# First layer: a third of the tokens in direct chunks, two thirds by seven block products in place of eight

**Profile.** How to read it: one execution, slowest core, us unless ns; L and a number is a source line. 1 busy time by engine, 2 the same in 40 slices (tenths; PEclk the granted TensorE clock), 3 DMA queues, 4 the chain that set the end, 5 groups by cost and what they waited for, 6 DMA issues and landing times.

```text
span 952.6 us, 15241 instructions
## 1 busy us (share of the span) xinstructions
PE 937.4 (98%) x5224; PEld 851.0 (89%) x5224; DVE 631.1 (66%) x1155; ACT 469.8 (49%) x898; POOL 493.9 (52%) x402
## 2 busy tenths in 40 slices
PE   7999999999999999999999998999999999999998
PEld 5888888887888888888888898999999999999998
DVE  6876667857668655776865557775677665655555
ACT  4763345434444433533322337565766657565642
POOL 2444334635545455453332256867576766666551
PEclk9999999999999999999999999999999999999999
DMA  7622332243332222232122222213123212232211
GB/s 209 203 90 62 112 125 78 81 132 96 111 105 82 98 99 97 70 106 60 55 59 63 66 68 66 80 53 88 49 84 122 77 65 69 67 133 66 66 45 66
DMA packets 44656, 83.96 MB, mean 88 GB/s; under 512 B 5056, under 2 KB 6976, under 8 KB 44608
## 3 DMA queue, kind: packets, MB, share of 16 engines
q1 hardware_dynamic: 44176, 82.95, 27.9%
q10 hardware_dynamic: 432, 0.43, 0.1%
HBM read 78.64 MB, written 4.72 MB: 88 GB/s over the span
## 4 chain that ended last, share of the span: by engine, by line
PE 92%; DVE 2%; DMA 2%; ACT 1%; POOL 1%; issue 1%; SPq 1%; ACTq 0%; POOLq 0%; DVEq 0%
PE bank L628 81%; PE bank L543 3%; PE bank L567 3%; PE bank L555 1%; DMA raw_w<-weights 1%; PE bank L540 1%; PE bank L578 1%; DMA k_sb<-kT 1%; POOL w_lo L410 1%; PE bank L597 0%; PE bank L590 0%; DVE acc L1129 0%; ACT hid L1012 0%; ACT w_hi L863 0%; DVE x_lo L1061 0%
## 5 line engine op out<-in xcount | busy, mean ns | idle before, releaser
L410 POOL TENSOR_TENSOR w_lo<-raw_w,w_hi 128x512 fp32r<-128x512 f32 x168 | 217.1, 1313 | 299.3 <-ACT w_hi L863 299.3
L628 PE MATMUL bank<-x_hi,w_hi 128*128 128x384 f32 (+3 forms) x816 | 292.8, 359 | 0.6 <-ACT p_sb L991 0.6
L628 PE MATMUL bank<-x_hi,w_lo 128*128 128x384 f32 (+3 forms) x816 | 289.2, 354 | 0.0
L628 PE MATMUL bank<-x_lo,w_hi 128*128 128x384 f32 (+3 forms) x816 | 289.0, 354 | 0.0
L628 PEld LDWEIGHTS bank<-x_hi,w_lo 128*128 128x128 f32 x816 | 153.6, 188 | 15.7
L628 PEld LDWEIGHTS bank<-x_hi,w_hi 128*128 128x128 f32 x816 | 153.7, 188 | 15.1 <-ACT p_sb L991 0.9
L628 PEld LDWEIGHTS bank<-x_lo,w_hi 128*128 128x128 f32 x816 | 153.8, 188 | 13.7
L1129 DVE TENSOR_TENSOR acc<-bank,acc 128x512 f32<-128x512 f32 (+1 forms) x220 | 130.9, 630 | 52.7 <-PE bank L628 52.6
L628 PE MATMUL bank<-w_hi,w2o_hi 128*128 128x384 f32 x384 | 129.0, 336 | 1.9 <-DVE acc L1225 1.9
L410 POOL TENSOR_TENSOR w2o_lo<-raw_w,w2o_hi 128x512 fp32r<-128x512 f32 x48 | 68.7, 1452 | 118.4 <-ACT w2o_hi L863 118.4
L628 PE MATMUL bank<-w_hi,w2o_lo 128*128 128x384 f32 x384 | 129.0, 336 | 0.0
(11 more groups left out here) (78 smaller groups left out, 1381.8 us busy)
## 6 DMA issues: line engine op xcount, KB each, us to landing
raw_w<-weights SPq DMA_DIRECT2D x240, 256.0 KB, 2.8
q_sb<-qT SPq DMA_DIRECT2D x15, 288.0 KB, 3.3
k_sb<-kT SPq DMA_DIRECT2D x30, 144.0 KB, 4.2
v_sb<-v_local SPq DMA_DIRECT2D x8, 390.0 KB, 4.9
out<-acc SPq DMA_DIRECT2D x2, 1536.0 KB, 6.8
v_sb<-v_strided SPq DMA_DIRECT2D x8, 325.0 KB, 4.3
out<-acc SPq DMA_DIRECT2D x4, 384.0 KB, 2.4
mask_sb<-consts_bf ACTq DMA_DIRECT2D x1, 224.0 KB, 3.3
```

What stands on the lines that cost most here:

```text
L410: nc.gpsimd.tensor_tensor(lo, raw_w[:, i, :], hi.bitcast(F32), ALU.subtract).then_inc(w_split[i], 1)
L628: mm = nc.tensor.matmul(ps[:, 0:width], w[:, col:col + P], x, start=(first and p == 0), stop=(last and p == 2), skip_group_check=True)
```

**Timings so far.**

- time, median of 3 runs: 952.86 us (952.72 to 954.08)
- the profiled execution's own time: 954.39 us, span 952.6 us
- PE / PEld busy: 98% / 89% of the span
- DVE / ACT / POOL busy: 66% / 49% / 52%
- granted TensorE clock: 0.996 of full speed
- HBM read, written: 78.64 MB, 4.72 MB

**Reference program.**

```python
batch, n_heads, seq, head_dim = (4, 8, 576, 64)      # 2304 tokens, model 512
mask_local = (rel >= 0) & (rel < stride)              # stride 32
mask_strided = (rel >= 0) & (pos[None, :] % stride == pos[:, None] % stride)
scores = np.where(masks[None, :, :, :], scale * np.matmul(q, k.transpose(0, 1, 3, 2)), -1000000000.0)
attn_out = np.matmul(softmax(scores), v)
# first layer, d_ff 1536
xn = x / np.sqrt(np.mean(x * x, axis=-1, keepdims=True) + 1e-06) * rms_g
g = xn @ w_gate
x = (g * (1.0 / (1.0 + np.exp(-g))) * (xn @ w_val)) @ w_out
# second layer, d_ff 2048
r = np.maximum(x @ w_in, 0.0)
out = (r * r) @ w_out
```

**Change tried.** Only the first 768 tokens of the first layer keep the direct form, in chunks of 512 and 256 tokens by turns: 24 chunks. Tokens 768 to 2303 are taken as two rounds of 768 tokens in the form of the second layer, six steps of 256 hidden columns each: a set of seven products for the gate, a set for the value, and both down halves of the step before. So there are five rounds, two of the first layer (twelve steps) and three of the second (24 steps). 35 attention steps stand alone; 13 are beside chunks. The tanh and the two gating products of a step are done on four tiles of 384 columns, after the five additions of each set. The token operands of a round are prepared in the steps of the round before, those of the first round beside chunks 12 to 18. The loops of the engines become straight code.

```diff
+WIDTH = (BLK, PAIR - BLK)
+CHUNKS1 = 2 * PARTS1
+TILES1 = KC * CHUNKS1
+ROUNDS = ((1, 1), (1, 2), (2, 0), (2, 1), (2, 2))
+STEPS_OF = tuple(PARTS1 // 2 if layer == 1 else PARTS2 for layer, _ in ROUNDS)
+FIRST_STEP = tuple(sum(STEPS_OF[:r]) for r in range(len(ROUNDS) + 1))
+STEPS1, STEPS = FIRST_STEP[2], FIRST_STEP[-1]
...
+SET_CHUNK = {20: 0, 22: 1}
+OPERAND_CHUNK = 12
...
+            def load_set(m):
+
+                for i in range(2):
+                    sp.wait_ge(w_split[i], PARTS1 + m)
+                    piece = weights1[2 * (m // 2 % (PARTS1 // 2)) + i, m % 2] if m < SETS1 else weights2[(m - SETS1) % PARTS2, i]
+                    sp.dma_start(raw_w[:, i, :], piece).then_inc(w_in[i], 16)
+
+            def load_out(n):
+
+                for c in range(C2):
+                    if c == 0 or n:
+                        sp.wait_ge(w_split[2 + c], n + (PARTS1 if c == 0 else 0))
+                    piece = weights1[2 * (n % (PARTS1 // 2)) + c, 2] if n < STEPS1 else weights2[(n - STEPS1) % PARTS2, 2 + c]
+                    sp.dma_start(raw_w[:, 2 + c, :], piece).then_inc(w_in[2 + c], 16)
...
+            for n in range(STEPS1):
+                load_set(2 * n + 2)
+                if n + 1 < STEPS1:
+                    load_out(n + 1)
+                    load_set(2 * n + 3)
+            for n in range(STEPS1, STEPS):
+                if n + 1 < STEPS:
+                    load_set(gate_set(n + 1))
+                load_out(n)
...
-            def early_chunk(b, i, last=False):
-
-                n = PARTS1 * (b - 1) + i
-                attention_step(*beside(b, i))
-                if not last:
-                    low1(i % 2, 0, n + 2)
-                    low1(i % 2, 1, n + 2)
-                if not isinstance(n, int) or n:
-                    low1((i + 1) % 2, 2, n + 1)
...
-            with pool.Fori(0, PARTS1 // 2 - 1) as pair:
-                next_parts(pair)
-            low_in(0)
-            for n in range(STEPS2):
-                if n + 1 < STEPS2:
-                    low_in(n + 1)
+            for c in range(CHUNKS1):
+                attention_step(*beside(c))
+                part = c // 2
+                if ends_load(c) and part + 2 < PARTS1:
+                    low1(part % 2, 0, part + 2)
+                    low1(part % 2, 1, part + 2)
+                if ends_load(c) and 1 <= part < PARTS1 - 1:
+                    low1((part + 1) % 2, 2, part + 1)
+                if c in SET_CHUNK:
+                    low_in(SET_CHUNK[c])
+            for n in range(STEPS1):
+                low_out(n)
+                low_in(2 * n + 2)
+                if n + 1 < STEPS1:
+                    low_in(2 * n + 3)
...
-            def up(n, pair, parity):
-
...
+            def begin_set(m, r):
+
+                a, b, c, _ = up_ps
+                begins = m == FIRST_SET[r]
                 for i in range(2):
-                    pe.wait_ge(w_split[i], sent2(i, n) + 1)
-                pe.wait_ge(s_split, n + 1)
+                    pe.wait_ge(w_split[i], PARTS1 + m + 1)
+                pe.wait_ge(s_split, m + 1)
...
+                if m > SETS1:
+                    pe.wait_ge(bank_read, m - SETS1)
+                elif m:
+                    pe.wait_ge((hidden, gated_done)[m % 2], 4 * ((m - 1) // 2) + 2)
+                multiply(a, m, A11, r, B11, True, False)
...
+                    pe.wait_ge(op_ready, OPERANDS * r + OPERANDS - 1)
+                if m:
+                    pe.wait_ge(combined, COMBINED * m)
+                else:
+                    pe.wait_ge(hid_done, CHUNKS1 + 1)
+                multiply(b, m, S2, r, T2, True, True)
+                multiply(c, m, S3, r, T3, True, True)
+
+            def end_set(m, r):
+
+                a, b, _, d = up_ps
+                multiply(d, m, S1, r, T1, True, False)
+                pe.wait_ge(p1_copied, m + 1)
+                multiply(a, m, A12, r, B21, False, True)
+                pe.wait_ge(combined, COMBINED * m + U2)
+                if m == FIRST_SET[r]:
+                    pe.wait_ge(op_ready, OPERANDS * (r + 1))
+                multiply(b, m, A22, r, T4, True, True)
+                pe.wait_ge(combined, COMBINED * m + C22)
+                multiply(d, m, S4, r, B22, False, True)
+
+            def down2(n, j):
+                if j == 0:
+                    pe.wait_ge(w_split[2], PARTS1 + n + 1)
+                    pe.wait_ge(w_split[3], n + 1)
+                    pe.wait_ge(h2_ready, 4 * (n + 1))
+                for d in range(KC):
+                    pe.wait_ge(out_added, TILES1 + TILES2 * n + KC * j + d + 1)
+                    for c in range(C2):
+                        last = product(out_bank(d, LATE_BANKS), w2o_hi[:, n % 2, c, :], w2o_lo[:, n % 2, c, :], d * P,
+                                       (h2_hi[:, n % 2, 2 * j + c, :], h2_lo[:, n % 2, 2 * j + c, :]), TB,
+                                       c == 0, c == C2 - 1)
+                    last.then_inc(out_done, 1)
...
+            begin_set(0, 0)
+            down(CHUNKS1 - 1, range(KC), LATE_BANKS)
+            end_set(0, 0)
+            begin_set(1, 0)
+            end_set(1, 0)
+            for n in range(1, STEPS1):
+                r = ROUND_OF[n]
                 for j in range(2):
-                    for d in range(KC):
-                        pe.wait_ge(out_added, TILES1 + TILES2 * n + KC * j + d + 1)
-                        for c in range(C2):
-                            last = product(out_bank(d, LATE_BANKS), w2o_hi[:, parity, c, :], w2o_lo[:, parity, c, :], d * P,
-                                           (h2_hi[:, parity, 2 * j + c, :], h2_lo[:, parity, 2 * j + c, :]), TB,
-                                           c == 0, c == C2 - 1)
-                        last.then_inc(out_done, 1)
-
-            pe.wait_ge(hid_done, CHUNKS1 + 1)
-            up(0, 0, 0)
-            down(CHUNKS1 - 1, 1, 1, SENT1 - 1, range(KC), LATE_BANKS, LAST)
-            for pair in range(PAIRS):
-                n0 = PARTS2 * pair
-                if pair:
-                    up(n0, pair, 0)
-                    down2(n0 - 1, 1)
-                with pe.Fori(0, PARTS2 // 2 - 1) as two:
-                    for i in range(1, 3):
-                        up(n0 + 2 * two + i, pair, i % 2)
-                        down2(n0 + 2 * two + i - 1, (i - 1) % 2)
-                up(n0 + PARTS2 - 1, pair, 1)
-                down2(n0 + PARTS2 - 2, 0)
-            down2(STEPS2 - 1, 1)
+                    begin_set(2 * n + j, r)
+                    end_set(2 * n + j, r)
+                for j in range(2):
+                    down2(n - 1, j)
+            for n in range(STEPS1, STEPS):
+                r = ROUND_OF[n]
+                begin_set(gate_set(n), r)
+                end_set(gate_set(n), r)
+                for j in range(2):
+                    down2(n - 1, j)
...
+            def copy_first(m):
+                act.wait_ge(product_done, PRODUCTS * m + P1)
+                nc.scalar.activation(p1_sb[:, :], up_ps[0][:, 0:TB], ACT.Copy).then_inc(p1_copied, 1)
...
+            def gated_step(n):
+
+                m = 2 * n
+                copy_first(m)
+                high_out(n)
                 if n:
                     act.wait_ge(h2_ready, 4 * n)
+                else:
+                    act.wait_ge(out_done, TILES1)
+                for tile, which in ((3, C22), (0, None), (1, C21), (2, C12)):
+                    if which:
+                        act.wait_ge(combined, COMBINED * m + which)
+                        gate = gated[:, tile, :]
+                    else:
+                        act.wait_ge(product_done, PRODUCTS * m + P2)
+                        gate = up_ps[0][:, 0:TB]
+                    nc.scalar.activation(hid2[:, tile, :], gate, ACT.Tanh, scale=0.5).then_inc(tanh_done, 1)
+                next_operands(n, True)
+                high_in(m + 2)
+                high_sums(m + 2)
+                copy_first(m + 1)
+                next_operands(n, False)
                 if n:
                     act.wait_ge(out_done, TILES1 + TILES2 * (n - 1))
+                for i, tile in enumerate(HIDDEN_ORDER[1]):
+                    act.wait_ge(hidden, 4 * n + i + 1)
+                    nc.scalar.activation(h2_hi[:, n % 2, tile, :], hid2[:, tile, :], ACT.Copy).then_inc(h2_hi_done, 1)
+                if n + 1 < STEPS1:
+                    high_in(m + 3)
+                    high_sums(m + 3)
...
+            def double_silu2(n, i):
+
+                tile = HIDDEN_ORDER[1][i]
+                dve.wait_ge(tanh_done, 4 * n + i + 1)
+                gate = gated[:, tile, :] if tile else up_ps[0][:, 0:TB]
+                nc.vector.scalar_tensor_tensor(out=gated[:, tile, :], in0=hid2[:, tile, :], scalar=1.0, in1=gate,
+                                               op0=ALU.add, op1=ALU.mult).then_inc(gated_done, 1)
+
+            def times_value(n, i):
+
+                tile = HIDDEN_ORDER[1][i]
+                dve.wait_ge(gated_done, 4 * n + i + 1)
```

(206 more changed lines are left out.)

502 lines of the change are left out of this document (206 added, 296 removed).

**Effect.** New time over old: 1.0155, so slower.

| | before | after |
|---|---|---|
| time, median | 953.37 us (952.72 to 954.08, 4 runs) | 968.42 us (966.32 to 969.63, 4 runs) |
| ratio, 95% interval | | 1.0155 (1.0134 to 1.0177): 1.6% slower |
| profiled execution: time, span | 954.39 us, 952.6 us | 969.18 us, 967.4 us |

The page after: busy time by engine, and the chain that ended last, by engine. TensorE's share of the chain was 92% before and VectorE's 2%.

What follows compares the result with a forecast made beforehand. TensorE was taken to bound the kernel wherever the change acts. From 953.37 us, 19.4 us less for matmuls, about zero for moved attention and an estimated 5 us given back led to a forecast of 938.5 us, between 931 and 950.

Steps and rivals of the forecast that it cites:

- The matmuls removed: First layer: 36 chunks of 512 tokens (295.6 us) give way to 1584 products of 384 columns (276.2 us), 19.4 us less.
- The attention moved to stand alone: Twelve attention steps moved from beside chunks to alone: about 2.1 us each either way, so about zero.
- What is given back: New steps: ScalarE's late copy for the value set, about 0.2 us a step; with short chunks and joins, estimated 5 us.
- By busy time neither should bound the step.: New steps: VectorE about 19 us of 23 (34 operations of 0.56 us), GpSimd 18 us a step; neither bounds.
- The way to the other side that was named: New steps: GpSimd's set, reload and copies form a serial chain of about 25 us; about 960 us; slower given 0.13.

**Why the prediction was wrong.**

The forecast was 938.5 us, between 931 and 950; the time is 968.4 us. The main cause: VectorE's operations with both inputs in SBUF are held up while GpSimd reads beside them, and in the new steps and the late chunks TensorE waits behind them. With GpSimd's operations on the first layer's weights replaced by quick writes that read nothing (the low parts and sums themselves are left out), and all waits and signals kept, the kernel took 941.4 us, 27.1 us less, and most steps 23.1 us for 24.0. With slower writes, so that GpSimd was as busy in the steps as before (220.2 us for 224.6), it took 949.3 us, 19.1 us less. So about 19 us are the hold-up of VectorE with GpSimd's pace about unchanged, and the other 8 us hang on that pace as well.

In what follows, a split matmul is one of those that make up the products of the two layers, the low hidden parts are what VectorE leaves of a hidden value when its high part is taken off, and the excess of the split matmuls is the time from one's start to the next beyond the undisturbed distance (0.173 us for 384 columns).

- **The matmuls removed.** Right: 36 chunks of 512 tokens for 1584 matmuls of 384 columns was put at 19.4 us less, and the starts of the matmuls show 20.2.
- **The attention moved to stand alone.** Put at zero, by one price of 2.1 us a step on either side. It cost 5.0 us: the attention alone became 31.2 us longer, and the attention beside the chunks 26.2 us shorter. The twelve steps are not all alike: alone, the step with a batch's norm starts its successor 5.2 us later, where most take 2.0 to 2.4. This rests on the two traces; no run undid this part.
- **What is given back.** This is the term that failed: 5 us, for late copies by ScalarE, short chunks and the joins of rounds. The excess of the split matmuls rose by 30.0 us, from 11.7 to 41.7. With the quick writes it is 14.5, a rise of 2.8, so without the hold-ups the term would have been about right. The 30.0, with the attention's 5.0 and the 20.2 of matmuls removed, make the 14.8 us between the two profiled executions.
- **"By busy time neither should bound the step."** This step of the reasoning, which let VectorE cost nothing, failed. It gave 34 operations of VectorE a step one price, 0.56 us, about 19 us of 23, read from the second layer on an operation that takes one input from a bank of PSUM. Beside GpSimd's reads the low hidden parts took 1.17 us on average and the product of gate and value 1.08, where the forms that read a bank kept 0.54. VectorE was busy 253.6 us in the twelve steps, 201.8 with the quick writes: 21.1 and 16.8 us a step; the 4.3 us between them are hold-ups. Even 21.1 is less than the 23 of the matmuls, so the sum of busy time didn't give the loss away: on the chain of waits a product of gate and value of 1.09 us and a low part of 1.40 stood ahead of the next matmuls. In the second layer the same low parts take 0.55 us, and 67 of the 91 that the trace before shows there from 592 us on have GpSimd beside them for less than a tenth of their time; the new step has two weight sets for one, and there GpSimd is busy 77% of the time (224.6 of 292.9 us).
- **The clock adds to it.** Three stretches of the first layer, 17.0 us in all, ran at a granted clock of 0.50, the lower level of 1.2 GHz. Each began within a wait of TensorE or at its end: 2.5 us at 275.9, 3.5 us at 313.5, and 1.9 us and a shorter one at 432.9. The kernel before had one such stretch from its first chunk on, 3.4 us long, early in the second layer. In the two longer ones a matmul of 384 columns starts 0.320 us after the last, for 0.173, so the 13.6 us more (17.0 less 3.4) cost at most about 13.6 x (1 - 0.173/0.320) = 6 us of the 30. With the quick writes there was none between the first chunk and the end of the second layer.

The three stretches at half clock in the kernel after (start and end, length, busy time of PE, PEld, DVE, ACT and POOL, mean granted clock, the DMA engines' busy share and GB/s):

```profile
...
275.90:279.30 3.40, 3.40 (x11) 2.99 (x12) 2.67 (x6) 0.00 (x0) 0.63 (x1) 0.50 0.51 148
313.50:320.30 6.80, 4.74 (x15) 4.74 (x16) 5.58 (x9) 1.43 (x3) 6.72 (x7) 0.50 0.37 112
432.90:439.70 6.80, 5.77 (x18) 5.77 (x19) 3.40 (x7) 1.52 (x3) 0.53 (x2) 0.50 0.01 2
...
```

- **The way to the other side that was named.** It was GpSimd's set, reload and copies as one serial chain of 25 us a step, and 960 us. The side was right and the engine was close, but not the way: with GpSimd only writing, and as busy as before (220.2 us), nine of the twelve steps kept 22.9 to 23.1 us. That run took 949.3 us, 8 us more than with quicker writes, by two single waits of ScalarE for GpSimd's sums, one in the late chunks and one in the second step; there a chain of this kind did cost time, but once and not in every step.

The direct chunks of the kernel before were far less exposed. Of their 48 low hidden parts of 512 columns three ran under GpSimd's work for over nine tenths of their time (median 1.66 us) and 27 for less than one tenth (0.69 us); the mean was 0.81. With the same writes in its first layer VectorE was 9.1 us less busy there (326.9 for 336.0), and the kernel took 952.15 us, a ratio of 0.9997 (0.9985 to 1.0009): these hold-ups cost nothing that can be measured. GpSimd was busy 44% of that stretch (222.7 of 506.8 us). The change put more two-input operations and more of GpSimd's reads into less TensorE time, and the hold-ups came out on the path.

**What to carry to other kernels.**

Price a VectorE operation by where its inputs lie and by what GpSimd does beside it: a price read where one input is a bank, or where GpSimd rests, doesn't carry over to two inputs in SBUF beside a busy GpSimd. When work moves off TensorE, add up the time of VectorE's two-input operations and of GpSimd's reads in the shorter step, and ask whether they must overlap; two shares that each look harmless may not fit together. No run here tried a cure, such as giving the low parts an input from a bank or moving GpSimd's reads, so what one is worth is open. A run in which the second engine only writes, in the same time and with the same signals, tells a hold-up from a lack of throughput.

**What the runs showed of the hardware.**

The hold-up doesn't depend on how much VectorE does. In the kernel after, an operation on 96x6 elements took 1.26 us beside GpSimd's subtraction and the next 1.22, while one of the same shape just before took 0.16. VectorE, then GpSimd:

```profile
...
256.96 0.16 DVE L1108 TENSOR_TENSOR rinv_ms<-rinv_sq,ms 96x6 f32<-96x6 f32 x1
257.16 1.26 DVE L1110 TENSOR_SCALAR correction<-rinv_ms 96x6 f32<-96x6 f32 x1
258.45 1.22 DVE L1113 TENSOR_TENSOR rinv_better<-rinv,correction 96x6 f32<-96x6 f32 x1
```

```profile
...
257.10 3.80 POOL L452 TENSOR_TENSOR w_lo<-raw_w,w_hi 128x512 fp32r<-128x512 f32 x3 [11.88 <-ACT w_hi L883]
```

Three subtractions in 3.80 us are 1.27 us each: each of the two small operations ended within 0.03 us of the end of one, the first of them with one input alone. It goes both ways: in the new steps GpSimd's sums of 256 columns took 0.74 us where none of VectorE's two-input operations ran beside them, and a median of 0.94, up to 1.44, where one did. The page "SBUF — State Buffer" of the Trainium skill, section "Who interferes with whom", says that a VectorE instruction with two SBUF inputs contends with a GpSimd instruction that reads SBUF, not with one that only writes it, and that the port pair which the two engines share is an exclusive lock, for which the second to issue fully blocks; it counts tensor_scalar, the first small operation, among those that can contend as well, when its operands meet conditions. The runs agree: with GpSimd beside them for over nine tenths of their time, the low parts of the new steps had a median of 1.46 us under its reads, and of 0.547 where writes stood in their place.
